# Guard and reciprocal of the row sums moved between the next step's row maxima, in pairs

**Trace summary.** The page is one execution under the profiler, slowest core; times in us unless marked ns, Lnnn a source line. Parts: engine busy times, 40 slices in busy tenths (PEclk is TensorE's granted clock), DMA queues, the critical chain, the costliest instruction groups (busy, mean ns, idle before and its releaser), DMA issues.

```text
span 1079.1 us, 18208 instructions
## 1 busy us (share of the span) xinstructions
PE 1058.9 (98%) x6848; PEld 876.0 (81%) x6848; DVE 649.2 (60%) x1484; ACT 401.6 (37%) x734; POOL 299.5 (28%) x349
## 2 busy tenths in 40 slices
PE   6999999999999999999999999999999999999998
PEld 5676667676799998888888888999898888888886
DVE  6999999999576555445445776634343334334332
ACT  4888888887452323223222322111111111111111
POOL 4767777778761000000000573700000000000000
PEclk9999999999999999999999999999999999999999
DMA  7746455543440000000000131201001001001001
GB/s 143 177 99 127 105 134 127 111 97 77 122 134 1 1 1 1 1 1 1 1 0 1 59 98 59 59 1 30 1 1 30 1 1 39 1 1 40 1 1 40
DMA packets 106727, 51.78 MB, mean 48 GB/s; under 512 B 64912, under 2 KB 102544, under 8 KB 106640
## 3 DMA queue, kind: packets, MB, share of 16 engines
q1 hardware_dynamic: 105456, 50.32, 19.0%
q10 hardware_dynamic: 1184, 0.30, 0.1%
HBM read 30.93 MB, written 4.72 MB: 33 GB/s over the span
## 4 chain that ended last, share of the span: by engine, by line
PE 81%; DVE 14%; issue 4%; ACT 0%; DMA 0%; SPq 0%; DVEq 0%; ACTq 0%
PE ps_h L1098 36%; PE ps_y L1124 36%; DVE neg_max L783 6%; DVE prob L799 5%; PE ps_scores L998 3%; PE ps_o L1077 3%; PE ps_pt L1017 1%; DVE thresh L789 1%; DVE row_sum L807 1%; DVE row_inv L815 1%; PE ps_rem L1023 1%; DMA qk_raw<-in_k_dram 0%; PE ps_rem L921 0%; PE ps_scores L930 0%; DVE x_halves L872 0%
## 5 line engine op out<-in xcount | busy, mean ns | idle before, releaser
L1098 PE MATMUL ps_h<-x_halves,w_late 128*128 128x512 f32 (+1 forms) x1440 | 316.0, 368 | 0.0
L1098 PEld LDWEIGHTS ps_h<-x_halves,w_late 128*128 128x128 f32 x1440 | 263.8, 188 | 36.1
L674 ACT ACTIVATE act_out<-ps_h 128x512 f32<-128x512 f32 (+1 forms) x80 | 44.5, 556 | 330.5 <-PE ps_h L1098 328.9
L1124 PE MATMUL ps_y<-g_hi,w_late 128*128 128x512 f32 (+1 forms) x480 | 146.4, 368 | 0.0
L1124 PE MATMUL ps_y<-w_late,g_hi 128*128 128x512 f32 x432 | 142.3, 390 | 0.0
L830 DVE TENSOR_TENSOR act_out<-ps_h,act_out 128x512 f32<-128x512 f32 (+1 forms) x80 | 51.0, 638 | 144.5 <-ACT act_out L674 144.5
L836 DVE CAST g_hi<-act_out 128x512 fp32r<-128x512 f32 (+1 forms) x160 | 79.7, 498 | 90.3 <-PE ps_y L1124 87.1
L839 DVE TENSOR_TENSOR g_lo<-act_out,g_hi 128x512 fp32r<-128x512 f32 (+1 forms) x160 | 123.4, 771 | 5.5
L667 ACT ACTIVATE act_out<-ps_h,neg_one 128x512 f32<-128x512 f32 (+1 forms) x80 | 51.7, 647 | 192.3 <-PE ps_h L1098 192.3
L490 POOL TENSOR_SCALAR prob<-prob,row_inv 128x576 f32<-128x576 f32 x144 | 105.7, 746 | 57.1 <-DVE row_inv L815 53.4
L624 ACT ACTIVATE expd<-ps_scores,neg_max 128x576 f32<-128x576 f32 x144 | 102.0, 741 | 35.9 <-DVE neg_max L783 35.7
(11 more groups left out here) (98 smaller groups left out, 1624.9 us busy)
## 6 DMA issues: line engine op xcount, KB each, us to landing
w_raw<-in_moe_w_in_dram SPq DMA_DIRECT2D x24, 256.0 KB, 2.9
w_raw<-in_moe_w_out_dram SPq DMA_DIRECT2D x24, 256.0 KB, 3.2
qk_raw<-in_k_dram SPq DMA_DIRECT2D x32, 144.0 KB, 3.3
out_dram<-xy SPq DMA_DIRECT2D x18, 256.0 KB, 3.0
qk_raw<-in_q_dram SPq DMA_DIRECT2D x30, 144.0 KB, 3.6
v_keys<-in_v_dram SPq DMA_DIRECT2D x32, 128.0 KB, 2.4
halves_odd<-halves_odd SPq DMA_DIRECT2D x24, 144.0 KB, 3.3
x_halves<-x_halves SPq DMA_DIRECT2D x21, 144.0 KB, 3.4
```

The costliest lines, as they stand in the source:

```text
L1098: last = nc.tensor.matmul(ps_h[:, c % 2, 0:width], w_in_block(w, c, kt), x_halves[:, x, kt, 0:width], start=kt == 0 and (w, x) == (0, 0), ...
L1124: last = nc.tensor.matmul(o, stays, moves, start=c == 0 and (w, g) == (0, 0), stop=c == NC - 1 and (w, g) == (1, 0))
```

**Old kernel.**

| what | value |
| --- | --- |
| time, median of 3 runs | 1080.09 us (1079.75 to 1081.31) |
| the profiled execution: its time, its span | 1080.86 us, 1079.1 us |
| TensorE busy, whole span | 1058.9 us (98%) |
| VectorE busy, whole span | 649.2 us (60%) |
| 60 to 100 us of the span, busy | TensorE 39.42, VectorE 39.20, ScalarE 34.98, GpSimd 29.42 us |
| row maxima (L783) | 144, 749 ns each |
| masks (L799) | 144, 816 ns each |

**Task.**

```python
scores = scale * np.matmul(q, k.transpose(0, 1, 3, 2))
thresh = np.max(scores, axis=-1, keepdims=True) - tau
scores = np.where(scores >= thresh, scores, -1000000000.0)
scores = scores - np.max(scores, axis=-1, keepdims=True)
attn = np.exp(scores)
attn = attn / (np.sum(attn, axis=-1, keepdims=True) + 1e-09)
return np.matmul(attn, v).astype(np.float32)
```

**Modification.** The guard (adding 1e-9) and the reciprocal of a step's two row sums become one operation each on two columns. They are no longer issued at the end of that step but in the next one: the guard behind the first row maximum, the reciprocal behind the second. The threshold of the odd tile is issued behind the mask of the even tile. GpSimd waits for one signal for two tiles.

```diff
-                wait_apart(pool, inv_done, n + 1, pool_passed)
+                wait_apart(pool, inv_done, n // 2 + 1, pool_passed)
...
-            def guard_sum(b, t):
-                n, at = TPB * b + t, slice(t % 4, t % 4 + 1)
-                dve.wait_ge(mask_done, n + 1)
+            def guard_sums(b, t0):
+                duo, at = (TPB * b + t0) // 2, slice(t0 % 4, t0 % 4 + 2)
+                dve.wait_ge(mask_done, 2 * duo + 2)
                 nc.vector.tensor_scalar(row_sum[:, at], row_sum[:, at], 1e-9, None,
                                         ALU.add).then_inc(guard_done, 1)
 
-            def invert_sum(b, t):
-                n, at = TPB * b + t, slice(t % 4, t % 4 + 1)
-                dve.wait_ge(guard_done, n + 1)
-                if positive(n - 3):
-                    dve.wait_ge(norm_done, n - 3)
+            def invert_sums(b, t0):
+                duo, at = (TPB * b + t0) // 2, slice(t0 % 4, t0 % 4 + 2)
+                dve.wait_ge(guard_done, duo + 1)
+                if positive(2 * duo - 2):
+                    dve.wait_ge(norm_done, 2 * duo - 2)
                 nc.vector.reciprocal(row_inv[:, at], row_sum[:, at]).then_inc(inv_done, 1)
...
             def step(b, j):
                 t0 = 2 * j - LEAD
-                if tile_lives(b, t0):
+                now, last = tile_lives(b, t0), tile_lives(b, t0 - 2)
+                if now:
                     row_max(b, t0)
+                if last:
+                    guard_sums(b, t0 - 2)
+                if now:
                     row_max(b, t0 + 1)
+                if last:
+                    invert_sums(b, t0 - 2)
+                if now:
                     threshold(b, t0)
+                    mask(b, t0)
                     threshold(b, t0 + 1)
-                    mask(b, t0)
                     mask(b, t0 + 1)
-                    guard_sum(b, t0)
-                    guard_sum(b, t0 + 1)
-                    invert_sum(b, t0)
-                    invert_sum(b, t0 + 1)
```

**Effect.** The kernel now needs 2.6% more time.

| what | before | after |
| --- | --- | --- |
| time, median of 5 runs | 1080.09 us | 1108.17 us (1107.2 to 1108.45) |
| ratio to before, 95% interval | 1 | 1.0255 (1.024 to 1.027) |
| the profiled execution: its time, its span | 1080.86, 1079.1 us | 1108.17, 1106.0 us |
| VectorE busy, 60 to 250 us of the span | 185.57 us | 173.69 us |
| TensorE busy, 60 to 250 us of the span | 186.59 us | 175.92 us |

The change makes the kernel 28 us slower, 2.55%. All of it lies in the attention stage. The two views by tile of the thresholds and masks, first of the kernel before, then of the changed one, give count, shortest, median and longest duration in ns, and the starts of the first and the last one in us.

What follows compares the result with a forecast made beforehand. The prediction took VectorE, in a loop with TensorE, to bound the attention stage: 0 to 0.08 us more per step, most likely 0.03, times 72 steps gives 2 us, so 1082 us, range 1074 to 1088.

Steps and rivals of the forecast that it cites:

- slower with 0.43: Chance given to the whole kernel getting slower; faster had 0.3 and within 0.2% had 0.27.
- the price of a threshold right before its own mask: On VectorE, each mask waits out its threshold's 0.17 us and a signal: twice 0.21 us for 0.29, 0.12 more.
- The saving on guard and reciprocal: On VectorE, two small operations fewer per step: guard and reciprocal fall from 0.39 to some 0.16 to 0.2 us.
- 0.1 us less: VectorE alone, attention stage: saves about 0.1 us per step, 7 us in 72 steps.
- the forecast's sum for the loop: Attention stage: odd mask and scores, maximum, reciprocal and threshold, even mask, odd threshold, together 3.48 to 3.53 us per step.
- a small operation at about 0.08 us: On VectorE, one lone small operation behind work it doesn't need costs about 0.08 us, estimated from 0.39 us of four.
- VectorE is in a loop with TensorE: Attention stage: odd scores start only after the odd mask, so the loop takes no less than today's step.
- its slack: Small operations between odd mask and maximum made 0.2 to 0.26 us of slack for odd scores; 0.28 us of them goes.
- 0 to 0.08 us per step: Attention stage: time the whole change adds per step, most likely 0.03, times 72 steps: 2 us.
- The forecast's way to the other side: Attention stage: scores come in time after all, VectorE keeps its 0.1 us per step, 1073 us; faster had chance 0.3.

**Why the prediction was wrong.**

I forecast 1082 us, in 1074 to 1088, and slower with 0.43; the kernel took 1108.17. The direction was right. The size was off by a factor of fourteen: about 2 us forecast, 28 measured.

**The main cause is the odd threshold behind the even mask, with the two-column guard (the addition of 1e-9 to two row sums at once) close behind it.** Each was put back alone and with the other. From 1108.17 us, putting both thresholds ahead of both masks again gives 1097.58, and splitting the guard into two of one column gives 1097.91; both together give 1086.32. What is left against 1080.76 us, 5.6, is the place of the small operations: with the guards back at the step's end, and only the reciprocal late, the time is 1083.01 us, with the reciprocal back too 1080.68. So the 28 us are 11.6 for the order of the thresholds, 10.3 for the width of the guard, 3.3 for its place between the maxima, 2.3 for the place of the reciprocal, and nothing for the pairing of the reciprocal. The split depends on the order in which the parts are put back: with the thresholds first it is 10.6 us for their order and 11.3 for the guard's width, so these two are nearly equal. Alone on the kernel before, the order of the thresholds costs 16.9 us.

**The step that failed first: the price of a threshold right before its own mask.** The forecast said "twice 0.21 us in place of 0.29, so 0.12 more" per step (its own figures give 0.13), and so took 0.29 us for the slots of two thresholds. It is the time from the even threshold's start to the even mask's, and it is there for the even threshold alone: with no other threshold inside, its median is 0.28 us in the changed kernel and 0.30 with the order alone changed, as the threshold lasts 0.19 to 0.20 us and the mask follows 0.09 behind its end. The odd threshold was hidden in it and cost nothing. The kernel before showed this: its two thresholds from 208.54 us on last 0.33 us together, to 208.87, and the even mask starts at 208.83, without waiting for the second. Behind the mask the odd threshold costs the whole 0.30 us, from 213.67 to 213.97 us in the changed kernel. The term is 0.30 us per step, not 0.12. The saving on guard and reciprocal was even a little larger than forecast, some 0.25 us in place of 0.19 to 0.23 (0.07 us are left for each where nothing waits). So VectorE alone needs a little more than before and not 0.1 us less: the shortest times from each of its instructions to the next, in 60 to 250 us of the span, add up to 3.46 us a step before and 3.53 after.

The same error stands in the forecast's sum for the loop in which VectorE and TensorE wait for each other, from one odd mask over the odd scores to the next odd mask: 0.29 us for reciprocal and even threshold and 0.21 for the odd one, 3.48 to 3.53 us in all. They take 0.36 and 0.30 us. With the guard in two narrow operations the loop reads 1.59 + 0.67 + 0.36 + 0.74 + 0.30 = 3.66 us, and five of nine steps there take 3.66 where seven of nine took 3.48 to 3.53 before. So the loop was seen rightly, and two of its terms were too small.

**The term that was missing: the guard's wait for GpSimd.** The forecast priced a small operation at about 0.08 us wherever it stands. That holds for one column. The guard of two columns lasted 0.157 to 0.160 us in 25 of 72 cases; in the other 47 it started during a subtraction on GpSimd and ended 0.02 to 0.03 us behind it, after up to 1.0 us, 15.3 us more in all. VectorE's next maximum stands behind it in order. Of one column and in the same place, 83 of 144 guards started at least 0.1 us ahead of the end of such a subtraction, and none took over 0.154 us. The Trainium skill, page "SBUF — State Buffer", section "Who interferes with whom", says that a VectorE `tensor_scalar` in a two-port mode shares a pair of ports with GpSimd, and that the one who comes second is blocked until the other's instruction ends. The trace agrees with such a block, 47 times of 47; the mode itself is in no trace. The page "VectorE: DVE Perf Modes" of the Trainium skill, section "Walkthrough: the 8-slice pipeline in each mode", asks for that mode operands in SBUF whose outermost dimension of more than one element has an even count, or the same count in source and destination. Two columns meet this, and one column has no such dimension, so the difference between them fits. At its old place, right behind the odd mask, the guard had one column and never took over 0.156 us.

**What held: VectorE is in a loop with TensorE, and the small operations behind the odd mask had been its slack.** With the thresholds' order put back and the guards of one column again, but still between the maxima, VectorE was busy 11 us less than before (638.1 against 649.2) and the kernel was still 5.6 us slower. Of the nine steps that repeat, the four short ones fell from 3.48 to 3.40 us on average, but the other five rose: 3.52 to 3.75 and 3.79, 3.90 to 4.22, 4.16 to 4.30 and 3.51 to 3.63 us. My reading of the traces is this: at the step's end guard and reciprocal cost little, since VectorE would wait for TensorE's scores there anyway; between the even maximum and the masks they lengthen the way from scores to the odd mask, on which TensorE's next odd scores wait (3.19 us before, 3.37 there). VectorE's waits for scores rose from 4.4 to 15.1 us in 190 us of the stage, and fell to 11.6 with the guards back at the step's end and to 4.1 with the reciprocal back too. How much of the 2.3 us of the late reciprocal comes by way of GpSimd, which waits for it, stays open. The forecast had put the whole change at 0 to 0.08 us per step; the moved small operations alone make 5.6 / 72 = 0.08.

**Why the 0.30 us cost 0.16 to 0.23 us per step.** On the kernel before, 16.9 / 72 = 0.23: seven steps of nine grew by 0.26 to 0.31 us, and the two longest by nothing and by 0.11 us. Behind narrow guards at the new place, where VectorE already waits more for scores, it is 11.6 / 72 = 0.16: four steps of nine differ by 0.26 us, the other five by 0.09 at most.

The forecast's way to the other side, VectorE keeping 0.1 us per step and 1073 us, could not come about: there was nothing to keep.

**What to carry to other kernels.**

The time between the start of a small operation and the start of what needs it is a latency, not a slot: before moving one, ask what else lies in its shadow, and which of the two the time was there for. Joining two one-column operations on VectorE can change what they wait for; look at what GpSimd does at the new place, and at the spread of the duration, not at its shortest. And an engine's small work was cheapest here where the engine waits for its partner anyway, even if in another order it would have less to do.

**What I had not expected of the hardware.**

- A VectorE addition on 128x2 float32 in SBUF took 0.157 to 0.998 us and ended 0.02 to 0.03 us behind GpSimd's subtraction in all 47 cases that met one. With the thresholds put back alone one that met an operation of one input on GpSimd (128x1024) waited as well, 0.68 us. The same addition on 128x1 took 0.142 to 0.154 us in all 83 cases that started at least 0.1 us ahead of a subtraction's end. The reciprocal on 128x2 seems not to wait: with the thresholds put back alone, two of them (at 278.78 and 282.14 us) took 0.154 us each and ended 0.18 to 0.19 us ahead of the subtraction on GpSimd during which they had started. In all kernels with that reciprocal 19 lay wholly within such a subtraction, and none took over 0.167 us.
- A one-column threshold lasts 0.19 to 0.21 us, but the mask that needs it starts 0.28 to 0.30 us (medians) after the threshold's start, on the same engine. In the kernel before, the odd threshold, which needs nothing of the even one, started 0.12 us after it.
